# Second mixture as one loop over planned tiles, with the first weights loaded for every tile

## What was changed

VectorE now makes a plan with one column per tile: the first row in xs, the expert, and the slot of its second weights. Counts are no longer raised to one, so an empty expert has no tile. All engines walk the plan in one loop over pairs of tiles; an odd number of tiles is rounded up. The first weights are loaded anew for each tile, in turn into two buffers that lie where the dense layer's first weights were. The second weights have four slots; those of experts 0 to 3 are loaded during the units, those of later experts by SyncE when the slot's expert has had its last tile, and TensorE picks the slot by a register. Rows and first weights are both loaded through ScalarE's queue. Declarations of buffers and semaphores are left out here.

```diff
+    NPLAN = NTOK // 128 + E + 2
+    NW2 = 4
...
-        WX = [ST[:, h, :] for h in range(UNITS)]
-        W1 = [x[:, 0:KT * F2].rearrange("p (k f) -> p k f", k=KT) for x in WX]
-        W2 = [x[:, KT * F2:KT * F2 + NF2 * DM].rearrange("p (k f) -> p k f", k=NF2) for x in WX]
+        W1 = [win_sb[:, :, :].rearrange("p k f -> p (k f)")[:, n * KT * F2:(n + 1) * KT * F2].rearrange(
+            "p (k f) -> p k f", k=KT) for n in range(2)]
+        W2 = ST[:, :, :].rearrange("p h s -> p (h s)")[:, 0:NW2 * NF2 * DM].rearrange(
+            "p (e k n) -> p e k n", e=NW2, k=NF2)
...
-        def tiles_of(eng, e):
-
-            n = eng.value_load(ntile[0:1, 0, bass.ds(e, 1)], min_val=1, max_val=NTOK // 128)
-            j0 = eng.value_load(ntile[0:1, 1, bass.ds(e, 1)], min_val=0, max_val=NTOK // 128 + E)
-            return n, j0
+        def tile_pairs(eng):
+
+            return eng.value_load(pairs[0:1, 0:1], min_val=1, max_val=NPLAN // 2 - 1)
+
+        def planned(eng, what, j, top):
+
+            return eng.value_load(plan[0:1, what, bass.ds(j, 1)], min_val=0, max_val=top)
...
-        def load_expert(eng, e, h):
-            eng.dma_start(W1[h], w1[e].rearrange("(k p) f -> p k f", p=128)).then_inc(s_w[h], 16)
-            eng.dma_start(W2[h], w2[e].rearrange("(k p) n -> p k n", p=128)).then_inc(s_w[h], 16)
+        def load_second(eng, e, s):
+            eng.dma_start(W2[:, e % NW2, :, :], w2[e].rearrange("(k p) n -> p k n", p=128)).then_inc(s, 16)
...
-            sp.wait_ge(s_sc, 16 * (NTOK // 128))
-            sp.wait_ge(s_pw, 16 * E)
-            with sp.Fori(0, E) as e:
-                n, j0 = tiles_of(sp, e)
-                with sp.Fori(0, n) as t:
-                    sp.wait_ge(s_gt, LEAD + j0 + t)
-                    sp.wait_ge(s_tt, LEAD + j0 + t)
-                    sp.dma_start(xg, xs[bass.ds(e * CAP + t * 128, 128), :]).then_inc(s_xg, 16)
-
-            n, j0 = tiles_of(sp, E - 1)
-            sp.wait_ge(s_gt, LEAD + j0 + n)
-            sp.wait_ge(s_tt, LEAD + j0 + n)
-            sp.dma_start(xg, xs[0:128, :]).then_inc(s_xg, 16)
+            sp.wait_ge(s_w2a, 16 * NW2)
+            sp.sem_inc(s_w2, NW2)
+            for e in range(NW2, E):
+                end = sp.value_load(last[0:1, e - NW2:e - NW2 + 1], min_val=0, max_val=NPLAN)
+                sp.wait_ge(s_ey, LEAD + end)
+                sp.sem_inc(s_seen, 1)
+                load_second(sp, e, s_w2l)
+                sp.wait_ge(s_w2l, 16 * (e - NW2 + 1))
+                sp.sem_inc(s_w2, 1)
...
-            n, j0 = tiles_of(pool, E - 1)
-            with pool.Fori(0, j0 + n) as j:
+            n2 = tile_pairs(pool)
+            with pool.Fori(0, n2 * 2) as j:
...
-                    load_expert(act, 0, 0)
+                    for e in range(NW2 // 2):
+                        load_second(act, e, s_w2a)
...
-                    load_expert(act, 1, 1)
+                    for e in range(NW2 // 2, NW2):
+                        load_second(act, e, s_w2a)
...
+            def load_first(j, n):
+                e = planned(act, 1, j, E - 1)
+                act.dma_start(W1[n], w1[bass.ds(e, 1), :, :].rearrange("o (k p) f -> p (o k) f", p=128)).then_inc(s_w1[n], 16)
+
+            def load_rows(j):
+                r = planned(act, 0, j, E * CAP - 128)
+                act.dma_start(xg, xs[bass.ds(r, 128), :]).then_inc(s_xg, 16)
+
             def copy_rows_t():
                 f(xgT, PB[:, B_T, 0:DM].rearrange("p (k t) -> p k t", k=KT), ACT.Copy).then_inc(s_tc, 1)
 
+            n2 = tile_pairs(act)
+            load_first(0, 0)
+            act.wait_ge(s_sc, 16 * (NTOK // 128))
+            act.wait_ge(s_pw, 16 * E)
+            load_rows(0)
+            load_first(1, 1)
             act.wait_ge(s_tt, LEAD + 1)
             copy_rows_t()
-
-            def experts(e2, more):
+            with act.Fori(0, n2) as i:
                 for h in range(2):
-                    e = e2 * 2 + h
-                    n, j0 = tiles_of(act, e)
-                    with act.Fori(0, n) as t:
-                        act.wait_ge(s_eh[0], j0 + t + 1)
-                        act.wait_ge(s_ey, LEAD + j0 + t)
-                        f(hT[:, 0:4, :], PB[:, 0, :].rearrange("p (k t) -> p k t", k=4),
-                          ACT.Relu).then_inc(s_er[0], 1)
-                        act.wait_ge(s_tt, LEAD + j0 + t + 2)
-                        copy_rows_t()
-                    if more:
-                        act.wait_ge(s_ey, LEAD + j0 + n)
-                        act.wait_ge(s_xg, (j0 + n + 2) * 16)
-                        load_expert(act, e + 2, h)
-
-            with act.Fori(0, E // 2 - 1) as e2:
-                experts(e2, True)
-            experts(E // 2 - 1, False)
+                    j = i * 2 + h
+                    act.wait_ge(s_gt, LEAD + j + 1)
+                    load_rows(j + 1)
+                    act.wait_ge(s_eh[0], j + 1)
+                    act.wait_ge(s_ey, LEAD + j)
+                    f(hT[:, 0:4, :], PB[:, 0, :].rearrange("p (k t) -> p k t", k=4), ACT.Relu).then_inc(s_er[0], 1)
+                    act.wait_ge(s_tt, LEAD + j + 2)
+                    copy_rows_t()
+                    act.wait_ge(s_eh[1], j + 1)
+                    load_first(j + 2, h)
+            act.wait_ge(s_xg, n2 * 32 + 16)
+            act.sem_inc(s_seen, 1)
+            for n in range(2):
+                act.wait_ge(s_w1[n], n2 * 16 + 16)
+                act.sem_inc(s_seen, 1)
...
-            V.tensor_scalar(padf[:, :], padf[:, :], 1.0, None, ALU.max).then_inc(s_pl, 1)
-            dve.wait_ge(s_pl, 4)
             V.tensor_tensor_scan(pacc[:, :], padf[:, :], padf[:, :], 0.0, ALU.add, ALU.bypass).then_inc(s_pl, 1)
+            V.tensor_scalar(pfree[:, :], padf[:, :], -128.0, float(CAP), ALU.mult, ALU.add).then_inc(s_pl, 1)
             dve.wait_ge(s_pl, 5)
-            V.tensor_copy(ntile[:, 0, :], padf[:, :])
-            V.tensor_tensor(ntile[:, 1, :], pacc[:, :], padf[:, :], ALU.subtract).then_inc(s_pad, 2)
+
+            def over_e(x):
+                return x.rearrange("p (o e) -> p o e", o=1).to_broadcast([128, NPLAN, E])
+
+            V.tensor_tensor(behind[:, :, :], jcol[:, :].rearrange("p (j o) -> p j o", o=1).to_broadcast([128, NPLAN, E]),
+                            over_e(pacc[:, :]), ALU.is_ge).then_inc(s_pl, 1)
+            dve.wait_ge(s_pl, 6)
+            V.tensor_tensor(shift[:, :, :], behind[:, :, :], over_e(pfree[:, :]), ALU.mult).then_inc(s_pl, 1)
+            V.tensor_reduce(psum[:, 1, :], behind[:, :, :], axis=AX.X, op=ALU.add).then_inc(s_pl, 1)
+            dve.wait_ge(s_pl, 8)
+            V.tensor_reduce(psum[:, 0, :], shift[:, :, :], axis=AX.X, op=ALU.add).then_inc(s_pl, 1)
+            V.tensor_scalar(psum[:, 1, :], psum[:, 1, :], float(E - 1), None, ALU.min).then_inc(s_pl, 1)
+            dve.wait_ge(s_pl, 10)
+            V.scalar_tensor_tensor(psum[:, 0, :], jcol[:, :], 128.0, psum[:, 0, :], ALU.mult, ALU.add).then_inc(s_pl, 1)
+            V.tensor_scalar(psum[:, 2, :], psum[:, 1, :], float(NW2), -float(NW2), ALU.is_ge, ALU.mult).then_inc(s_pl, 1)
+            dve.wait_ge(s_pl, 12)
+            V.tensor_scalar(psum[:, 0, :], psum[:, 0, :], cnt[:, E - 1:E], None, ALU.min).then_inc(s_pl, 1)
+            V.tensor_tensor(psum[:, 2, :], psum[:, 2, :], psum[:, 1, :], ALU.add).then_inc(s_pl, 1)
+            V.tensor_scalar(pfree[:, 0:1], pacc[:, E - 1:E], 0.5, 0.25, ALU.mult, ALU.add).then_inc(s_pl, 1)
+            dve.wait_ge(s_pl, 15)
+            V.tensor_scalar(pfree[:, 0:1], pfree[:, 0:1], MAGIC, MAGIC, ALU.add, ALU.subtract).then_inc(s_pl, 1)
+            V.tensor_copy(plan[:, :, :], psum[:, :, :])
+            V.tensor_copy(last[:, :], pacc[:, :])
+            dve.wait_ge(s_pl, 16)
+            V.tensor_copy(pairs[:, :], pfree[:, 0:1]).then_inc(s_pad, 2)
             dve.wait_ge(s_pad, 4)
 
-            n, j0 = tiles_of(dve, E - 1)
-            with dve.Fori(0, j0 + n) as j:
+            n2 = tile_pairs(dve)
+            with dve.Fori(0, n2 * 2) as j:
...
-            with pe.Fori(0, E // 2) as e2:
+            n2 = tile_pairs(pe)
+            with pe.Fori(0, n2) as i:
                 for h in range(2):
-                    e = e2 * 2 + h
-                    n, j0 = tiles_of(pe, e)
-                    with pe.Fori(0, n) as t:
-                        j = j0 + t
+                        j = i * 2 + h
                         pe.wait_ge(s_tc, j + 1)
-                        pe.wait_ge(s_w[h], (e2 + 1) * 32)
+                        pe.wait_ge(s_w1[h], (i + 1) * 16)
                         for c in range(NF2):
                             a = c // 4
                             if c % 4 == 0:
...
                                 ins.then_inc(s_eh[a], 1)
                         pe.wait_ge(s_xg, (j + 2) * 16)
                         rows_t()
+                        e = planned(pe, 1, j, E - 1)
+                        slot = planned(pe, 2, j, NW2 - 1)
+                        pe.wait_ge(s_w2, e + 1)
```

(25 more changed lines are left out.)

## The program it belongs to

```python
x = attention(q, k, v, a_re, a_im)        # 4 x 768 = 3072 tokens, 384 channels
h = x @ w_in                              # 384 -> 2048
...
x = (P(h) / Q(h)) @ w_out                 # 2048 -> 384

# second mixture: E = 8 experts, w1 [8, 384, 1024], w2 [8, 1024, 384], float32
xn = x / (norm(x) + 1e-6)
en = emb / (norm(emb) + 1e-6)
logits = xn @ en.T / tau
idx = argmax(logits, axis=1)
gate = softmax(logits)[token, idx]
for e in range(E):
    mask = idx == e
    if not mask.any():
        continue
    out[mask] = gate[mask] * (relu(x[mask] @ w1[e]) @ w2[e])
```

## Where the time went without the edit

| What | Value |
|---|---|
| median of 3 runs | 1256.26 us (1255.09 to 1258.65) |
| profiled execution, its own time | 1257.56 us |
| profiled execution, span | 1255.8 us |
| TensorE products busy | 1109.3 us, 88% of the span |
| VectorE / ScalarE / GpSimd busy | 641.4 / 558.8 / 164.3 us |
| first products of the second mixture, L1439 | 175.5 us in 1488 instructions |
| second products of the second mixture, L1449 | 165.4 us in 496 instructions |
| stores of result tiles | 31 |

### Its profile

How to read it: one execution, slowest core, us unless ns; L and a number is a source line. 1 busy time by engine, 2 the same in 40 slices (tenths; PEclk the granted TensorE clock), 3 DMA queues, 4 the chain that set the end, 5 groups by cost and what they waited for, 6 DMA issues and landing times.

```text
span 1255.8 us, 15939 instructions
## 1 busy us (share of the span) xinstructions
PE 1109.3 (88%) x5483; PEld 807.0 (64%) x5484; DVE 641.4 (51%) x1084; ACT 558.8 (44%) x760; POOL 164.3 (13%) x113
## 2 busy tenths in 40 slices
PE   0079899999999799999999999895588999999996
PEld 0078766666676466676566666453567788888774
DVE  4736269689789489789599445544011111111110
ACT  4444366687577487677686454553010111110100
POOL 3212002012022012021021000001000000000000
PEclk9999989999999799999899999998799999999998
DMA  9531601601702601702602500300263611111113
GB/s 295 96 74 38 133 1 39 123 12 38 152 1 54 139 1 38 152 1 56 134 2 42 154 1 7 113 1 33 74 219 128 217 38 38 38 38 38 38 31 113
DMA packets 53605, 92.22 MB, mean 73 GB/s; under 512 B 4755, under 2 KB 47780, under 8 KB 53152
## 3 DMA queue, kind: packets, MB, share of 16 engines
q1 hardware_dynamic: 37920, 55.97, 20.5%
q10 hardware_dynamic: 12096, 25.96, 5.9%
q0 software_dynamic: 3520, 9.47, 2.0%
HBM read 61.39 MB, written 12.42 MB: 59 GB/s over the span
## 4 chain that ended last, share of the span: by engine, by line
PE 64%; DVE 18%; issue 6%; ACT 6%; DMA 5%; SPq 1%; ACTq 0%; DVEq 0%; POOL 0%; POOLq 0%
PE PB L1315 16%; PE PB L1439 12%; PE PB L1449 12%; PE PB L1328 10%; PE PB L1234 3%; PE PB L1255 3%; PE PB L1270 2%; DVE mw L1042 2%; DMA ST<-w 2%; DVE mt L1043 2%; PE PB L1266 2%; DVE ST L835 2%; ACT mt L569 2%; PE PB L1285 2%; PE PB L1402 1%
## 5 line engine op out<-in xcount | busy, mean ns | idle before, releaser
L1315 PE MATMUL PB<-xT,win_sb 128*128 128x384 f32 x768 | 278.3, 515 | 12.8 <-DVE mt L1045 12.7
L1328 PE MATMUL PB<-wout_sb,g_sb 128*128 128x392 f32 x768 | 269.0, 500 | 4.6 <-DVE g_sb L1053 4.6
L1315 PEld LDWEIGHTS PB<-xT,win_sb 128*128 128x128 f32 x768 | 149.2, 201 | 112.1 <-issue 17.7
L1328 PEld LDWEIGHTS PB<-wout_sb,g_sb 128*128 128x128 f32 x768 | 144.4, 193 | 101.2 <-DVE g_sb L1053 5.9
L1439 PEld LDWEIGHTS PB<-im_sb,ST 128*128 128x128 f32 x1488 | 174.5, 196 | 18.9 <-DMA ST<-w 10.4
L1439 PE MATMUL PB<-im_sb,ST 128*128 128x128 f32 x1488 | 175.5, 279 | 9.2 <-DMA ST<-w 8.0
L1449 PE MATMUL PB<-ST,tmp 128*128 128x384 f32 x496 | 165.4, 487 | 4.0 <-ACT tmp L569 4.0
L569 ACT ACTIVATE tmp<-PB 128x512 f32<-128x512 f32 x31 | 18.5, 597 | 255.6 <-PE PB L1439 200.4
L1449 PEld LDWEIGHTS PB<-ST,tmp 128*128 128x128 f32 x496 | 91.8, 190 | 62.1 <-issue 4.6
L1042 DVE SCALAR_TENSOR_TENSOR mw<-mw,coef,PB 128x768 f32<-128x768 f32 x64 | 64.6, 1009 | 108.6 <-ACT mt L569 108.6
L569 ACT ACTIVATE mw<-PB,coef 128x768 f32<-128x768 f32 x64 | 57.5, 899 | 122.3 <-PE PB L1315 122.0
(11 more groups left out here) (154 smaller groups left out, 1322.7 us busy)
## 6 DMA issues: line engine op xcount, KB each, us to landing
ST<-w ACTq DMA_DIRECT2D x16, 1536.0 KB, 9.4
ST<-tmp SPq DMA_DIRECT2D x48, 193.5 KB, 5.1
ST<-tmp SPq DMA_DIRECT2D x48, 192.0 KB, 7.9
re_sb<-xs SPq DMA_DIRECT2D x32, 193.0 KB, 2.4
re_sb<-re_t SPq DMA_DIRECT2D x8, 576.0 KB, 5.3
im_sb<-im_t SPq DMA_DIRECT2D x8, 576.0 KB, 6.9
k_sb<-k_t SPq DMA_DIRECT2D x8, 576.0 KB, 5.8
q_sb<-q_t SPq DMA_DIRECT2D x8, 576.0 KB, 7.8
```

Source lines behind the costliest of these rows:

```text
L1315: ins = mm(PB[:, B_H[i % 2], 0:BLK], win_sb[:, k, i * 128:(i + 1) * 128], xT[:, h, k, :], start=(k == 0), stop=(k == KT - 1))
L1328: ins = mm(PB[:, B_X2[t], 0:DM + E], g_sb[:, i % NG, t * 128:(t + 1) * 128], wout_sb[:, i, :], start=(i == 0), stop=(i == NF - 1))
```

## On the chip

Change in run time: -1.5%.

The changed kernel took 1238.13 us (1237.57 to 1238.96) against 1257.45 us of the kernel before on the same chip, a ratio of 0.9849 with a 95% interval of 0.9831 to 0.9867: 19.3 us faster. The forecast was 1211 us (1204 to 1224).

What follows compares the result with a forecast made beforehand. TensorE was taken to bound the second mixture: 28 x 10.85 = 303.8 us, plus 2.5 us low clock, plus 3 us register reads, 309.3 us against 354.2 us; 44.9 us less gives 1211 us, range 1204 to 1224 us.

Steps and rivals of the forecast that it cites:

- Which experts are empty, read from DMA packets under 512 B: Second mixture: packets under 512 B around stores show experts without rows; their tiles go, so 28 of 31 tiles stay.
- Waits for weights go: Second mixture, TensorE: second weights lie ahead, first weights have a tile's time and land in 6.4 us at best.
- Register reads on TensorE mostly hide; I allow 0.1 us a tile, 3 us.: Second mixture, TensorE: reading registers in each tile was to add 0.1 us a tile, 3 us in all.
- Rows land near 4.5 us: Each second-mixture tile: rows go out behind first weights at about 2 us, landing before TensorE wants them at 5.36 us.
- The start of the stage: Ahead of the second mixture: the longer plan was to run beside the pad rows' writes; no size was given.
- The case named as the strongest way to slower: Second mixture: first weights take 10.4 us, rows land 2.2 us late per tile, 62 us, giving 1270 us; slower 0.04.

## Afterwards

### Why the prediction missed, and what it had right

The direction was right and so was the source of the gain; the size was not: 44.9 us of gain forecast, 19.3 us measured (1257.45 to 1238.13 us). The main cause of the measured gain is that three of eight experts are empty and their tiles are gone, 28 tiles instead of 31. Three tiles are 32.6 us, and waits for weights and products at a lower clock were 17.8 us more of the second mixture before; against these 50.4 us stand 26.8 us that the second mixture now takes beyond its bare tiles, and 4.7 us of later start. With those tiles put back (32 after rounding to pairs) the changed kernel took 1299.0 us, 41 us more than the 1257.8 us of the kernel before. The main cause of the miss is where TensorE reads two registers, the expert and the slot (which of the four places of second weights a tile uses): with these reads moved ahead of the tile's first product and nothing else changed, the kernel took 1219.2 us instead of 1238.1 us.

What the kernel before showed of such reads is this: the first two, at 901.9 and 902.6 us, lie under a product that ran until 906.2 us (product: start us, length us; loads: duration in ns, first and last start in us).

```profile
901.05 5.17 PE PB L1449 x16
L266 PEldq TENSOR_LOAD <-ntile x7: 297/301/308, 901.9 to 1228.7; - x7
L267 PEldq TENSOR_LOAD <-ntile x7: 298/301/308, 902.6 to 1229.4; - x7
```

The steps of the prediction, one by one:

- **Which experts are empty, read from DMA packets under 512 B.** Right: the trace after has 28 stores. In the kernel before, three experts' stores held no row, which made three tiles of 10.85 us pure loss.
- **Waits for weights go.** Right: no product waited for weights in the trace after, although the first weights are loaded once for each tile, 34 MB more in all. They landed in 6.3 us (median) within a tile of 11.59 us.
- **"Register reads on TensorE mostly hide; I allow 0.1 us a tile, 3 us."** This term of the sum was mis-sized, and it is the step that failed most: it is 0.55 us of gap on average (15.3 us in 28 tiles) plus 0.26 us for a second product that starts with its pipeline empty (7.3 us), 22.6 us in all, of which moving the reads gave back 18.9 us. The prediction gave no reason for the 0.1 us. The kernel before bears it out only for another place: there such reads stood behind a whole second product, once per expert, and were free. In the change they stand in every tile behind the wait for the next rows, where the sequencer has handed over nothing but three transposes behind the running first product.
- **Rows land near 4.5 us, "before TensorE wants them at 5.36 us".** The landing came out right, at 4.4 us into the tile, though by another way: the forecast had the rows queue behind first weights that land 2.6 us into the tile, but those landed at about 1.2 us, and the row load went out at 1.8 us and took 2.6 us. The need was wrong. The first register read comes 0.2 us after the landing, from it to the next product 1.7 us pass, and the transposes end at 5.69 us, so rows had to be there by about 3.8 us. With ScalarE's read of the row number moved ahead of its wait, TensorE's first read came 0.8 us sooner in the tile and the kernel took 1222.2 us, with TensorE's own instructions unchanged.
- **The start of the stage.** The plan itself was free, as forecast: it was ready at 879.2 us, while the writes of pad rows lasted until 885.0 us. But the forecast had no term for a later start, and it came 4.7 us later after the last routing count. It left out what an empty expert does to the slots: with slots 0 and 1 free at once, SyncE started a 1.5 MB load of second weights at 881.9 us, beside the first weights and the first rows, and a second one at 893.9 us when the first had landed. The first row load took 9.05 us; with the second weights of experts 4 to 7 held back until rows of later tiles had landed it took 3.80 us, a late row load in the fourth tile went too, and the kernel took 1228.7 us.
- **The case named as the strongest way to slower, slow first weights in every tile.** It did not come: they landed in 6.3 us (median). Its own sum, 1211 + 62, is 1273 us and not 1270 us.
- **The misplaced reads and SyncE's loads together** account for the miss within about 1 us: with the reads moved ahead and the later second weights held back the kernel took 1209.95 us, where 1211 us was forecast. That the two figures lie so close is in part luck, as two small errors offset each other: the 3 us allowed for register reads were not needed (306.5 us of second mixture where 309.3 us was forecast), and the start was still about 1.2 us later than in the kernel before. A third candidate, the second weights addressed by a register in every product, is small: from a fixed place the kernel took 1236.1 us, 2 us less, with overlapping intervals.

The Trainium skill, "Advanced Engine Details and Errata", section "Sequencer and Instruction Queues", describes a sequencer that queues engine instructions, up to 64 for TensorE, and executes control instructions itself. The traces here fit this, if a register read is counted as such a control instruction: reads placed behind a long product were free, reads behind a wait that had just ended cost 1.7 us less what was left of the products and transposes ahead of them. The Trainium skill, "DMA: Bandwidth & Descriptors", section "Issuing engines are not separate DMA queues", says that transfers issued by different engines share the same 16 DMA engines. The traces agree: with SyncE's load beside them, the first weights in ScalarE's queue took 11.7 us instead of 7.5 us, and the rows behind them 9.05 us instead of 3.80 us.

### What to carry to other kernels

Put a register read where the engine still has a long product to run, so ahead of a wait that ends late and not between such a wait and the next product. When a load's deadline is worked out, count back from the moment the array needs the next product and take off what the sequencer must still do behind the wait. When tiles or experts vanish from a loop, look at what their absence sets free at once: slots that come free early start large loads just when the first small one is on the path.

### What was unexpected of the hardware

- A pair of register reads on TensorE is 0.30 us each as an instruction, and 1.7 us from the first one to the start of the next product (1208.6 to 1210.26 us). Hidden or not by position alone, this was 18.9 us of 1238 us.
- A gap ahead of the second product costs another 0.26 us, whether it is 0.3 or 1.3 us long, as the product behind it reads 5.42 instead of 5.16 us. With the gap its first weight load starts together with it (1210.26 and 1210.27 us); without, in the run with TensorE's reads ahead, the weight load starts 0.27 us before the transposes end (1019.43 and 1019.70 us).
- A 193 KB row load takes 2.6 us (median) when the first weights ahead of it have landed, 3.80 us behind 1.5 MB of first weights in its own queue, 5.59 us beside one load of 1.5 MB from SyncE's queue, and 9.05 us with both.
- The first tile's first product took 7.27 us instead of 5.36 us after TensorE had waited some 21 us for its first rows. The granted clock was 0.50 from 885 to 896.5 us, the lower of its two levels, 1.2 GHz, and 0.76 on average from 896.5 to 904 us, when it rose to 2.4 GHz.
